# A three-stage kernel: both parts of h as one moving operand of the experts' second products

### What does this kernel compute?

```python
x = attention(q, k, v, lam)                 # [1536, 512], heads side by side
logits = x @ w_gate; e = argmax(logits)     # one expert of 8 for each row
gate = softmax(logits)[e]
y = gate * (relu(x @ w1[e]) @ w2[e])        # w1 512x1024, w2 1024x512
h = y @ w_in                                # 512x2048
out = (h - tanh(h)) @ w_out                 # 2048x512
```

### What was edited?

The low part of h now lies behind its high part in one tile, and so do the parts of the sorted rows. In a second product the high weight is loaded once and multiplies both parts of h in one matmul of 464 columns; the low weight multiplies the high part as before. The two halves of such a result lie side by side in a bank, so an expert's output takes four banks, 4 to 7, and is the sum of two sides: ScalarE copies one side out (in two halves of two blocks), VectorE adds the other, and the high and low parts are made from the sum in memory. There is only one set of these banks, so the next expert's second product waits for the sums. First products keep their three matmuls; they go to banks 0 to 3 and run two units ahead of the second product (one in the first expert), and h has three buffers. The loop over experts is written out, loads of w2 come two units later than those of w1, and the low part of win moves from VectorE to GpSimd.

```diff
-        x2_l = sb("x2_l", [P, KT, PAD], F32R)
+        x2, x2_l = twice("x2", "x2_l", [P, KT, PAD])
...
-        xs_h = sb("xs_h", [P, KT, PAD], F32R, at=experts_mem)
-        xs_l = sb("xs_l", [P, KT, PAD], F32R, at=experts_mem)
+        xs = sb("xs", [P, KT, 2, PAD], F32R, at=experts_mem)
...
-        h_h = sb("h_h", [P, 2, WIN], F32R, at=experts_mem)
-        h_l = sb("h_l", [P, 2, WIN], F32R, at=experts_mem)
+        h_parts = sb("h_parts", [P, HB, 2, WIN], F32R, at=experts_mem)
...
-        psYs = [bank[:, b:b + 2, :].rearrange("p b (a t) -> p (b a) t", a=2)[:, :, 0:WIN] for b in (4, 6)]
+        def both(b):
+            return bank[:, b, 0:2 * WIN].rearrange("p (a t) -> p a t", a=2)
+
+        def y_bank(half, side):
+
+            return bank[:, 4 + 2 * half:6 + 2 * half, side * WIN:(side + 1) * WIN]
+
+        def h_bank(unit):
+
+            return unit % 2 if unit < JT else unit % 4
 
         def ge(eng, semaphore, value):
 
             if not (type(value) is int and value <= 0):
                 eng.wait_ge(semaphore, value)
+
+        def two(pe, b, lh, ll, r, start, stop):
+
+            pe.matmul(both(b), lh, r, start=start, stop=False, skip_group_check=True)
+            return pe.matmul(both(b)[:, 0], ll, r[:, 0], start=False, stop=stop, skip_group_check=True)
 
...
-            expert(0, 0, first=True)
-            with eng.Fori(0, (E - 2) // 2) as i:
-                for s in range(2):
-                    expert(2 * i + 1 + s, (1 + s) % 2)
-
+            for e in range(E - 1):
+                expert(e)
             eng.wait_ge(ov_step, OV_KNOWN)
             n_ov = eng.value_load(ov_n[0:1, 0:1], min_val=0, max_val=OV)
-            expert(E - 1, (E - 1) % 2, last=True)
+            expert(E - 1)
...
-            return bank[:, 6 + t % 2, :].rearrange("p (k t) -> p k t", k=KT)
+            return bank[:, 2 + t % 2, :].rearrange("p (k t) -> p k t", k=KT)
...
+            for u in range(STG):
+                first_weights(bass.ds(0, 1), u, u, free=False)
+                second_weights(bass.ds(0, 1), u, u, free=False)
+            for t in range(NT - UN, NT):
+                store_x(t)
+            for u in range(STG, UNITS + 2):
+                if u < UNITS:
+                    first_weights(bass.ds(u // JT, 1), u % JT, u)
+                if u - 2 >= STG:
+                    second_weights(bass.ds((u - 2) // JT, 1), (u - 2) % JT, u - 2)
+                if u % JT == STG:
+                    e = u // JT
+
+                    ge(sp, winh_ready, e)
+                    sp.dma_start(win[:, :, bass.ds(e * WP, WP)],
+                                 w_in[bass.ds(e, 1)].rearrange("a p k f -> p (a k) f")).then_inc(wi_in, 16)
...
+            def win_low(e):
+                pool.wait_ge(winh_ready, e + 1)
+                pool.tensor_tensor(win_l[:, :, bass.ds(e * WP, WP)], win[:, :, bass.ds(e * WP, WP)],
+                                   win_h[:, :, bass.ds(e * WP, WP)].bitcast(F32), ALU.subtract).then_inc(winl_ready, 1)
...
+                    if e == 1 and j == 1:
+                        win_low(0)
+                    if e and j == JT - 2:
+                        win_low(e)
...
-            def hidden(j, unit):
+            def hidden(buf, unit, b, free):
                 act.wait_ge(first_done, unit + 1)
-                act.activation(h_h[:, j % 2], bank[:, j % 4, 0:WIN], ACT.Relu).then_inc(hh_ready, 1)
+                ge(act, second_done, free)
+                act.activation(h_parts[:, buf, 0], bank[:, b, 0:WIN], ACT.Relu).then_inc(hh_ready, 1)
...
-            def y_out(done, off, side, earlier):
-                act.wait_ge(second_done, done)
-
-                ge(act, y_low_ready, earlier)
-                act.copy(x2_h[:, :, bass.ds(off, WIN)], psYs[side]).then_inc(y_high_ready, 1)
+            def y_in(expert_no, off):
+
+                for half in range(2):
+                    if half:
+                        act.wait_ge(second_done, JT * expert_no)
+                    else:
+                        act.wait_ge(y_half_done, expert_no)
+                    act.copy(rows[:, 2 * half:2 * half + 2, bass.ds(off, WIN)], y_bank(half, 1)).then_inc(y_side_ready, 1)
+
+            def y_out(expert_no, off):
+                act.wait_ge(y_sum_ready, 2 * expert_no)
+                act.copy(x2_h[:, :, bass.ds(off, WIN)], x2[:, :, bass.ds(off, WIN)]).then_inc(y_high_ready, 1)
+
+            def win_high(e):
+                act.wait_ge(wi_in, 16 * e + 16)
+                act.copy(win_h[:, :, bass.ds(e * WP, WP)], win[:, :, bass.ds(e * WP, WP)]).then_inc(winh_ready, 1)
...
+            def first_expert():
+                for u in range(JT):
+                    hidden(u % HB, u, h_bank(u), 0)
+                    scale(LATER[u])
+                    w1_high(u + 2, u + 2)
+                    if u + 1 < JT:
+                        ge(act, second_done, u)
+                        w2_high(u + 1, u + 1)
+                    take(LATER[u])
+                win_high(0)
+
+            def expert(e):
+                if e == 0:
+                    return first_expert()
+                off = act.value_load(off_i[0:1, e - 1:e], min_val=0, max_val=N)
                 for j in range(JT):
                     unit = JT * e + j
+                    if unit + 2 < UNITS:
+                        act.wait_ge(first_done, unit + 1)
+                        w1_high(j + 2, unit + 2)
+                    hidden(unit % HB, unit, h_bank(unit), unit - HB + 1)
+                    if j == 1:
+                        y_in(e, off)
+                    act.wait_ge(second_done, unit - 1)
+                    w2_high(j, unit)
+                    if j == 2:
+                        y_out(e, off)
+                    if j == 4:
+                        win_high(e)
...
-            def hidden(j, unit):
+            def hidden_low(buf, unit, src):
                 dve.wait_ge(hh_ready, unit + 1)
-                dve.scalar_tensor_tensor(h_l[:, j % 2], bank[:, j % 4, 0:WIN], 0.0, h_h[:, j % 2].bitcast(F32),
+                dve.scalar_tensor_tensor(h_parts[:, buf, 1], src, 0.0, h_parts[:, buf, 0].bitcast(F32),
                                          ALU.max, ALU.subtract).then_inc(hl_ready, 1)
...
-            def y_out(high, off, side):
-                dve.wait_ge(y_high_ready, high)
-                dve.tensor_tensor(x2_l[:, :, bass.ds(off, WIN)], psYs[side], x2_h[:, :, bass.ds(off, WIN)].bitcast(F32),
-                                  ALU.subtract).then_inc(y_low_ready, 1)
-
-            def expert(e, side, first=False, last=False):
-                if not first:
-                    off = dve.value_load(off_i[0:1, bass.ds(e - 1, 1)], min_val=0, max_val=N)
+            def y_in(expert_no, off):
+
+                for half in range(2):
+                    sl = slice(2 * half, 2 * half + 2)
+                    dve.wait_ge(y_side_ready, 2 * expert_no - 1 + half)
+                    dve.tensor_tensor(x2[:, sl, bass.ds(off, WIN)], y_bank(half, 0), rows[:, sl, bass.ds(off, WIN)],
+                                      ALU.add).then_inc(y_sum_ready, 1)
+
+            def y_out(expert_no, off):
+                dve.wait_ge(y_high_ready, expert_no)
+                dve.tensor_tensor(x2_l[:, :, bass.ds(off, WIN)], x2[:, :, bass.ds(off, WIN)],
+                                  x2_h[:, :, bass.ds(off, WIN)].bitcast(F32), ALU.subtract).then_inc(y_low_ready, 1)
...
+            def expert(e):
+                if e == 0:
+                    return first_expert()
+                off = dve.value_load(off_i[0:1, e - 1:e], min_val=0, max_val=N)
                 for j in range(JT):
                     unit = JT * e + j
+                    buf = unit % HB
+                    if unit + 2 < UNITS:
                         w1_low(j + 2, unit + 2)
+                    hidden_low(buf, unit, bank[:, h_bank(unit), 0:WIN])
+                    if j == 1:
+                        y_in(e, off)
+                    if j == 3:
+                        y_out(e, off)
 
...
-            def first_product(off, j, unit):
+            def first_product(off, j, unit, b):
 
                 pe.wait_ge(w1h_ready, unit + 1)
                 pe.wait_ge(w1l_ready, unit + 1)
                 for k in range(KT):
-                    i = three(pe, bank[:, j % 4, 0:WIN], w1_h[:, j % 2, k, :], w1_l[:, j % STG, k, :],
-                              xs_h[:, k, bass.ds(off, WIN)], xs_l[:, k, bass.ds(off, WIN)], k == 0, k == KT - 1)
+                    i = three(pe, bank[:, b, 0:WIN], w1_h[:, j % 2, k, :], w1_l[:, j % STG, k, :],
+                              xs[:, k, 0, bass.ds(off, WIN)], xs[:, k, 1, bass.ds(off, WIN)], k == 0, k == KT - 1)
                 i.then_inc(first_done, 1)
 
-            def second_product(j, unit, side):
+            def second_product(j, unit, buf, summed):
                 pe.wait_ge(w2l_ready, unit + 1)
                 pe.wait_ge(hl_ready, unit + 1)
                 for k in range(KT):
```

(160 more changed lines are left out.)

4 lines of the change are left out of this document (1 added, 3 removed).

### What does the profiler show before the change?

The page is one execution under the profiler, slowest core; times in us unless marked ns, Lnnn a source line. Parts: engine busy times, 40 slices in busy tenths (PEclk is TensorE's granted clock), DMA queues, the critical chain, the costliest instruction groups (busy, mean ns, idle before and its releaser), DMA issues.

```text
span 543.0 us, 10842 instructions
## 1 busy us (share of the span) xinstructions
PE 512.3 (94%) x3948; PEld 454.9 (84%) x3949; DVE 366.3 (67%) x513; ACT 257.4 (47%) x467; POOL 318.9 (59%) x263
## 2 busy tenths in 40 slices
PE   5999749999999999999899999999999999999994
PEld 4999639999999999999788888888888888888883
DVE  7443275864645546455279999989987775997771
ACT  1222316765666647665255555544534444443431
POOL 4866045644444444444279898976855553865553
PEclk9999868999999999999999999999999999999998
DMA  8988335666676766756350000000100000100002
GB/s 310 333 297 279 147 86 182 218 208 198 218 233 192 232 217 205 230 180 214 118 214 1 1 0 1 1 1 29 50 0 1 1 0 1 59 21 0 1 1 77
DMA packets 32410, 64.56 MB, mean 119 GB/s; under 512 B 3696, under 2 KB 7792, under 8 KB 32368
## 3 DMA queue, kind: packets, MB, share of 16 engines
q1 hardware_dynamic: 30448, 57.71, 32.2%
q0 software_dynamic: 1920, 6.29, 3.4%
HBM read 57.69 MB, written 6.29 MB: 118 GB/s over the span
## 4 chain that ended last, share of the span: by engine, by line
PE 82%; DMA 5%; DVE 3%; issue 3%; ACT 2%; POOL 1%; SPq 1%; ACTq 0%; DVEq 0%; POOLq 0%
PE bank L318 24%; PE bank L320 23%; PE bank L319 23%; DMA wst<-in_w_dram 4%; PE bank L1156 2%; PE bank L1131 2%; PE bank L1142 2%; PE bank L1178 1%; PE bank L1242 1%; PE bank L1168 1%; ACT x_h L742 1%; PE bank L1185 1%; PE bank L1317 1%; POOL out_dram L650 1%; DMA x_sorted<-token_rows,tokid 1%
## 5 line engine op out<-in xcount | busy, mean ns | idle before, releaser
L608 POOL TENSOR_TENSOR w_l<-wst,w_h 128x512 fp32r<-128x512 f32 x64 | 84.5, 1321 | 102.7 <-ACT w_h L713 102.6
L658 POOL TENSOR_SCALAR big<-h_sq 128x512 uint8<-128x512 f32 x48 | 80.4, 1674 | 39.8 <-ACT h_sq L797 39.5
L671 POOL TENSOR_TENSOR g_l<-g,g_h 128x512 fp32r<-128x512 f32 x48 | 63.9, 1332 | 45.5 <-ACT g_h L807 45.5
L318 PE MATMUL bank<-wo_h,g_h 128*128 128x512 f32 x192 | 75.3, 392 | 0.0
L320 PE MATMUL bank<-wo_l,g_h 128*128 128x512 f32 x192 | 75.1, 391 | 0.0
L319 PE MATMUL bank<-wo_h,g_l 128*128 128x512 f32 x192 | 74.6, 389 | 0.0
L320 PE MATMUL bank<-x_l,win_h 128*128 128x512 f32 x188 | 74.3, 395 | 0.0
L318 PE MATMUL bank<-xs_h,w_h 128*128 (+1 forms) x256 | 71.7, 280 | 2.6 <-issue 1.4
L318 PE MATMUL bank<-x_h,win_h 128*128 128x512 f32 x188 | 74.1, 394 | 0.0
L319 PE MATMUL bank<-x_h,win_l 128*128 128x512 f32 x188 | 73.7, 392 | 0.0
L318 PE MATMUL bank<-h_h,w_h 128*128 128x232 f32 x256 | 71.3, 279 | 1.8 <-DVE h_l L1021 1.8
(11 more groups left out here) (159 smaller groups left out, 1097.6 us busy)
## 6 DMA issues: line engine op xcount, KB each, us to landing
wst<-in_w_dram SPq DMA_DIRECT2D x128, 256.0 KB, 3.0
qk_in<-in_qk_t_dram SPq DMA_DIRECT2D x12, 512.0 KB, 6.2
kv_in<-in_kv_dram SPq DMA_DIRECT2D x12, 512.0 KB, 5.3
win<-in_w_in_dram SPq DMA_DIRECT2D x8, 512.0 KB, 4.6
wo<-in_w_out_dram SPq DMA_DIRECT2D x8, 512.0 KB, 7.8
token_rows<-x_sb SPq DMA_DIRECT2D x12, 256.0 KB, 3.6
x_sorted<-token_rows,tokid POOLq DMA_INDIRECT x12, 4.5
out_dram<-rows,tokid POOLq DMA_INDIRECT x12, 3.1
```

The costliest lines, as they stand in the source:

```text
L318: pe.matmul(dst, lh, rh, start=start, stop=False, skip_group_check=True)
L608: pool.tensor_tensor(w2_l[:, j % STG], wst2[:, j % STG], w2_h[:, j % 2].bitcast(F32), ALU.subtract).then_inc(w2l_ready, 1)
L658: pool.tensor_scalar(big[:, f % 2], h_sq[:, f % 2], T * T, None, ALU.is_ge).then_inc(big_ready, 1)
L671: pool.tensor_tensor(g_l[:, f % 2], g[:, f % 2], g_h[:, f % 2].bitcast(F32), ALU.subtract).then_inc(gl_ready, 1)
```

### How fast was the old version?

| | before |
|---|---|
| time, median of 3 runs | 545.13 us (544.68 to 545.95) |
| profiled execution, its own time | 544.77 us |
| its span in the trace | 543.0 us |
| TensorE matmuls, busy | 512.3 us (94%), 3948 |
| TensorE weight loads, busy | 454.9 us (84%) |
| VectorE / ScalarE / GpSimd busy | 366.3 / 257.4 / 318.9 us |
| chain of waits that ended last: TensorE | 82% |
| mean granted TensorE clock | 0.978 |

### What was predicted before the run?

The prediction took TensorE to bound the expert stage: 545.1 - 3.7 (fewer matmuls) - 3.5 (less waiting) + 1.7 (end of the stage) = 539.6 us, range 535.5 to 544.5.

### Did it help?

Slower: a run takes 1.0% more time than it did.

The kernel got slower by 1%: 549.53 us (median of 12 runs, 547.87 to 554.88) against 545.36 us for the kernel before in the same comparison (median of 12 runs), a ratio of 1.010 with a 95% interval of 1.0067 to 1.0133. The profiled execution took 549.39 us, its span is 547.7 us.

The account below looks back on a forecast made before the run.

Parts of the forecast that it names:

- fewer matmuls: Second products of the expert stage: a pair of matmuls saves 0.014 us, 256 times, 3.7 us in all.
- waits that would vanish: Expert stage: running two units ahead on four banks removes 0.5 us of waiting in seven experts, 3.5 us.
- The price of the wide matmul: Second products: 464 columns take some 0.209 us, so a pair costs 0.321 us instead of 0.335 us.
- the 0.75 us of waiting per expert: TensorE in each expert: 21.4 us of matmuls in a 22.2 us period, the rest waiting, some for h's low part.
- room in a period of 21 us: ScalarE and VectorE in each expert: the added copy, add and cast fit; two first products, 2.7 us, cover the sum.
- The loss at the end: Between experts and dense stage: half copy and half add 1.0 us, with signals and a longer low clock 1.7 us.
- The strongest way to the other side: Each expert's second product waits for the bank-emptying sum behind weight casts, 1.2 us in seven experts: 551.5 us; slower 0.14.

### Why was the prediction wrong?

The forecast was 539.6 us (535.5 to 544.5), from 3.7 us for fewer matmuls, 3.5 us for waits that would vanish, and 1.7 us lost at the end of the expert stage. The kernel took 549.5 us, 4.2 us more than before. Of the miss of 9.9 us, 8.8 us are waits of TensorE in the traces: 3.5 us were to go, and 5.3 us were added.

**The price of the wide matmul was right.** A pair of 464 and 232 columns was put at 0.321 us against 0.335 us for three narrow ones; the starts in the changed kernel lie 0.2165 + 0.106 = 0.323 us apart, and a second product takes 1.28 to 1.31 us instead of 1.34 us.

**The step that failed is that most of the 0.75 us of waiting per expert would go, because ScalarE and VectorE "have room in a period of 21 us".** The old waits, some of them for the low part of h, did go. New ones came for the low part of w1, which VectorE makes for every first product: with 0.9 us for the low part of w2 at the last unit, TensorE's waits in experts 2 to 8 rose from 3.9 to 9.2 us. That is the main cause of the slowdown. VectorE has room on the average, but not where the first products need it. In the middle of each expert the subtraction for x2, the output rows that the dense stage needs, stands ahead of w1's in VectorE's queue, as before. But it reads both operands from memory (SBUF) now, where the kernel before read one of them from PSUM, and it stands still while GpSimd subtracts for w2: 2.17 us where GpSimd begins first, 1.12 us without GpSimd. W1's subtraction behind it is held up likewise, 1.7 us instead of 0.7 us. At the end of each expert the subtraction for win, the first weight of the dense stage, now on GpSimd, holds up w1's subtraction once more, up to 2.9 us. TensorE then waits 0.6 us at the one place and 0.3 us at the other. A sign of it stood in the trace of before, where w1's subtraction took 1.72 us instead of 0.7 us at one place beside GpSimd's for w2.

Four runs show it. With GpSimd's subtraction for w2 cut to 8 columns, and the order of all queues kept, w1's subtraction fell from 1.18 to 0.82 us in the mean and x2's from 2.13 to 1.12 us; the waits fell to 0.6 us and the kernel took 537.8 us. With only x2's subtraction moved to a place where it begins ahead of GpSimd's the kernel took 543.3 us, and the waits of 0.6 us were gone; with only win's subtraction given back to VectorE it took 545.6 us, and the waits of 0.3 us were gone. With both moves it took 538.8 us. So the forecast's sum was about that of a kernel without these two collisions. That x2's subtraction became exposed by losing its operand in PSUM rests on the comparison of the two kernels, since no run gave that operand back: in the kernel before it took 1.12 us although GpSimd's had begun 0.9 us ahead of it and ran on beside it for 0.4 us.

The Trainium skill, page "SBUF — State Buffer", section "SBUF: two separate sides", states that VectorE and GpSimd share a pair of memory ports, that the instruction which starts first holds it to its end while the other stands still, and that a VectorE instruction with two inputs in SBUF needs it against a GpSimd instruction that reads SBUF. The trace agrees: x2's subtraction took 1.12 us beside GpSimd with one operand in PSUM, and with both in SBUF 2.17 us, ending 1.0 us behind GpSimd's.

**The loss at the end came out near its number, in part by luck.** It was put at 1.7 us: 1.0 us for half a copy and half an add ahead of the cast, and 0.7 us for signals and a longer low clock, for which the forecast had no row. The idle time between the experts and the dense stage grew by 0.45 us, and the dense stage took 1.3 us longer in the trace, its first twelve matmuls 5.25 us instead of 4.27 us. The granted clock there is 0.5, which is 1.2 GHz, behind an idle time of 2.95 us. With eight idle matmuls in that gap the clock stayed at its full level and the kernel took 546.6 us, 2.9 us less. But the kernel before has a low clock there too, and that the 1.3 us are the change's doing is not shown: with only win's subtraction given back the idle time was the same 2.95 us, and the first twelve matmuls took 4.31 us.

**The strongest way to the other side** was that the second product of each expert would wait for the sum that empties its banks, at 551.5 us. The time came out near that, but not by that wait: in all seven experts that could wait the second product begins 0.11 to 0.12 us behind the last matmul of the first product ahead of it, as these lines of TensorE's timeline in the changed kernel show for one.

```profile
206.95 0.27 PE L339 MATMUL bank<-xs,w_h 128*128 x1
207.07 0.38 PE L332 MATMUL bank<-h_parts,w_h 128*128 128x464 f32 x1
```

What the rival had right is that the casts and sums of the new bank scheme share queues with the weights of later units.

Open is how much of the first 109 us is the change's: in single profiles that stretch varies from 107.9 us (only x2's subtraction moved) to 111.1 us (only win's given back), with waits for gathered rows in it.

### What carries over to other kernels?

- Before work is added to VectorE or moved to GpSimd, look in the trace for the subtractions with both operands in memory: where GpSimd began first they took 1.7 to 2.9 us here instead of 0.7 to 1.1 us. Room must be there at the places where the next weights are made, not in the mean of a period.
- When results leave PSUM earlier and the rest is done in memory, operations that were free of GpSimd become exposed to it. Placing one of them two units later, of the eight units of an expert, where it begins ahead of GpSimd's, was worth 6.3 us in 549.5 us.
- A cheaper matmul shows little while the engine that uses it waits for weights: splitting the wide matmuls again changed the time by 0.2 us.

### What did the runs show of the hardware?

Which engine is held up depended here on which one began first. In the changed kernel GpSimd's subtraction for w2 began 0.1 us ahead of VectorE's for x2, and VectorE's took 2.17 us. In the kernel with x2's subtraction moved and win's given back VectorE's began 0.3 us ahead of GpSimd's, and GpSimd's took 1.97 us instead of 1.29 us; TensorE did not wait for it. VectorE's line comes first, then GpSimd's lines of the same stretch:

```profile
208.22 1.12 DVE L1097 TENSOR_TENSOR x_l<-x,x_h  x1
...
205.88 1.30 POOL L626 TENSOR_TENSOR w_l<-wst,w_h 128x512 fp32r<-128x512 f32 x1 [0.46 <-ACT w_h L733]
208.53 1.97 POOL L626 TENSOR_TENSOR w_l<-wst,w_h 128x512 fp32r<-128x512 f32 x1 [1.35 <-ACT w_h L733]
```

And the idle time at the end of the experts has a second price: in the changed kernel 2.95 us without a matmul were followed by about 6 us at half the clock. The price is not fixed by the idle time: behind the same 2.95 us the first twelve matmuls took 5.25 us here and 4.31 us with win's subtraction alone given back to VectorE. These are the windows of the changed kernel (length; busy time of PE, PEld, DVE, ACT and POOL with their instructions; granted clock, DMA share and GB/s):

```profile
272.00:274.00 2.00, 2.00 (x6) 1.52 (x6) 0.66 (x1) 0.00 (x0) 0.00 (x0) 0.50 0.87 261
274.00:276.00 2.00, 2.00 (x6) 1.57 (x5) 0.00 (x0) 0.00 (x0) 0.00 (x0) 0.50 1.05 397
276.00:278.00 2.00, 2.00 (x6) 1.55 (x5) 0.00 (x0) 0.86 (x2) 0.08 (x1) 0.54 1.04 390
278.00:280.00 2.00, 2.00 (x10) 1.59 (x9) 1.67 (x3) 1.34 (x3) 1.99 (x2) 1.00 1.05 397
```

The eight idle matmuls of float32, 128 columns each, that kept the clock up are seen as sixteen instructions in the trace, 0.11 us apart, 1.95 us in all.
